# Third weight times output weight in unrounded fp32, spread up to the first block, with two banks for the group outputs

## What was changed

The operands of `w34` are no longer split: `w3` and `w_out` are loaded as they are, as fp32, and one unrounded fp32 matmul stands in place of three fp32r ones. All eight tiles of `w3` have a place of their own. The first piece is issued before the scores of slot 0, the other 31 are spread over slots 0 to 22. The loads move with them, X The splits of the `w12` tiles move from slots 21 to 29 to slots 13 to 29. The running sums of the decay move to the place of the first `w12` tiles, which are loaded later. Up to slot 19 the group outputs alternate between banks `O` and `U`.

```diff
--- before.py
+++ after.py
@@ -54,11 +54,13 @@
...
     SLOTS = GROUPS + 2
-    W_SLOT, W_END, B_SLOT = 2, 22, 23
+    B_SLOT = 23
...
-        return range((s - W_SLOT) * 8 // 5, (s - W_SLOT + 1) * 8 // 5) if W_SLOT <= s < W_END else range(0)
+        if s < 0:
+            return range(1)
+        return range(1 + s * 31 // B_SLOT, 1 + (s + 1) * 31 // B_SLOT) if s < B_SLOT else range(0)
@@ -68,7 +70,7 @@
...
-    W12_SLOT = (21, 22, 23, 24, 25, 26, 28, 29)
+    W12_SLOT = (13, 15, 17, 19, 21, 25, 27, 29)
...
@@ -142,25 +144,19 @@
...
         probs, _ = at("probs", [P, 2, 896], F32)
-        pT, PT_AT = at("pT", [P, 2, 2, 1024], F32R)
+        pT, _ = at("pT", [P, 2, 2, 1024], F32R)
         assert place[0] <= nc.sbuf_usable_end, place[0]
...
-        cum, _ = at("cum", [HEADS, 4, S], F32, PT_AT)
-        cum_parts, _ = at("cum_parts", [HEADS, 2, S], F32R, PT_AT + 4 * 4 * S)
+        cum, _ = at("cum", [HEADS, 4, S], F32, W_AT)
+        cum_parts, _ = at("cum_parts", [HEADS, 2, S], F32R, W_AT + 4 * 4 * S)
...
-        w3T, w3_raw = [], []
-        for i in range(4):
-            place_i = W_AT + (2 + i) * TILE_B if i < 2 else XS_PLACE + (i - 2) * TILE_B
-            w3T.append(at(f"w3T{i}", [P, 2, FT, P], F32R, place_i)[0])
-            w3_raw.append(at(f"w3_raw{i}", [P, FT * P], F32, place_i + HALF_B)[0])
-        wout, _ = at("wout", [P, FT, 2, DM], F32R, W_AT + 4 * TILE_B)
-        wout_raw, _ = at("wout_raw", [P, FT, 2, DM], F32, W_AT + 4 * TILE_B)
+        w3T = [at(f"w3T{i}", [P, FT, P], F32, W_AT + 2 * TILE_B + i * HALF_B)[0] for i in range(FT)]
+        wout, _ = at("wout", [P, FT, DM], F32, W_AT + 6 * TILE_B)
         w34, _ = at("w34", [P, FT, 2, DM], F32R, W_AT + FT * TILE_B)
@@ -197,10 +193,8 @@
...
-        wout_in = [sem(f"wout_in{i}") for i in range(2)]
-        wout_hi, wout_lo = sem("wout_hi"), sem("wout_lo")
-        w3_in = [sem(f"w3_in{i}") for i in range(4)]
-        w3T_hi, w3T_lo = sem("w3T_hi"), sem("w3T_lo")
+        wout_in = [sem(f"wout_in{i}") for i in range(4)]
+        w3_in = [sem(f"w3_in{i}") for i in range(FT)]
         w34_ps, w34_hi, w34_lo = sem("w34_ps"), sem("w34_hi"), sem("w34_lo")
@@ -236,6 +230,14 @@
...
+        def o_bank(s):
+            return U if s % 2 == 1 and s < B_SLOT - 3 else O
+        def o_free(s):
+            return evacs_to(s - 2 if s < B_SLOT - 2 else s - 1)
         def v_parts(x):
@@ -271,28 +273,32 @@
...
             def load_w3(n):
-                if n >= 4:
-                    sp.wait_ge(w34_ps, n - 3)
-                sp.dma_start(w3_raw[n % 4][:, :], w3t[n]).then_inc(w3_in[n % 4], 16)
+                sp.dma_start(w3T[n][:, :, :].rearrange("p f n -> p (f n)"), w3t[n]).then_inc(w3_in[n], 16)
+            def load_wout(i):
+                sp.dma_start(wout[:, 2 * i:2 * i + 2, :],
+                             w_out[2 * i * P:(2 * i + 2) * P, :].rearrange("(i p) n -> p i n", p=P)).then_inc(wout_in[i], 16)
...
             load_qk(0)
+            load_w3(0)
+            load_wout(0)
             load_qk(1)
             load_v(0)
-            sp.wait_ge(parted, 2)
+            load_wout(1)
...
                 for part in range(2):
+                    sp.wait_ge(parted, part + 1)
                     sp.dma_start(kb[64 + part:65 + part, h, :].bitcast(F32),
                                  cum_parts[h:h + 1, part, :].bitcast(F32)).then_inc(cum_in[h], 16)
-                sp.dma_start(wout_raw[:, 4 * h:4 * h + 4, LO, :],
-                             w_out[h * DM:(h + 1) * DM, :].rearrange("(i p) n -> p i n", p=P)).then_inc(wout_in[h], 16)
-                load_w3(h)
+                load_wout(2 + h)
+            load_w3(1)
             sp.dma_start(cum_dram.rearrange("h a s -> h (a s)"),
@@ -302,23 +308,24 @@
...
                     load_v(p + 1)
-                if s in (0, 1):
+                if s < FT - 2:
                     load_w3(s + 2)
...
                     sp.dma_start(g_col[:, :], g).then_inc(g_in, 16)
-                if s in (4, 5):
-                    load_w12(s - 4)
+                if s in (9, 10):
+                    sp.wait_ge(cum_saved, 16)
+                    for h in range(2):
+                        sp.wait_ge(cum_in[h], 32)
+                    load_w12(s - 9)
                 if grp == 2 and p + 1 < PAIRS:
...
                     load_cum(2 * p + 2)
-                for n in w34_ends(s):
-                    if n + 4 < FT:
-                        load_w3(n + 4)
-                if s in (17, 21):
-                    sp.wait_ge(w34_ps, FT if s == 21 else 6)
-                    for t in range(4, FT) if s == 21 else (2, 3):
+                if s in (12, 17, 22):
+                    sp.wait_ge(w34_ps, {12: 4, 17: 6, 22: FT}[s])
+                    for t in {12: (2, 3), 17: (4,), 22: (5, 6, 7)}[s]:
                         load_w12(t)
@@ -485,15 +492,15 @@
...
                 pe.wait_ge(pT_lo, units_to(s))
-                if s >= 1:
-                    pe.wait_ge(x_ready, evacs_to(s - 1))
+                if s >= 2:
+                    pe.wait_ge(x_ready, o_free(s))
                 flat = pT[:, s % 2, :, :]
...
                             c0 = kt * P + 64 * side
-                            mm = pe.matmul(ps[:, O, side * P:(side + 1) * P].rearrange("p (a n) -> p a n", a=2),
+                            mm = pe.matmul(ps[:, o_bank(s), side * P:(side + 1) * P].rearrange("p (a n) -> p a n", a=2),
                                            vv[:, p % 2, kt, side * P:(side + 1) * P], flat[:, :, c0:c0 + 64],
...
@@ -511,21 +518,23 @@
...
                 if quarter == 0:
-                    pe.wait_ge(w3T_lo, n + 1)
+                    pe.wait_ge(w3_in[n], 16)
                     if n >= 2:
...
                 for fb in range(2 * quarter, 2 * quarter + 2):
-                    if n == 0:
-                        pe.wait_ge(wout_lo, fb + 1)
-                    for x, (a, b) in enumerate(PASSES):
-                        mm = pe.matmul(ps[:, Y + n % 2, :], w3T[n % 4][:, a, fb, :], wout[:, fb, b, :],
-                                       start=(fb == 0 and x == 0), stop=(fb == FT - 1 and x == 2))
+                    if n == 0 and fb % 2 == 0:
+                        pe.wait_ge(wout_in[fb // 2], 16)
+                    mm = pe.matmul(ps[:, Y + n % 2, :], w3T[n][:, fb, :], wout[:, fb, :],
+                                   start=(fb == 0), stop=(fb == FT - 1))
                 if quarter == 3:
...
                 if j == 0:
+                    if n == 0:
+                        pe.wait_ge(x_ready, evacs_to(B_SLOT - 4))
                     if n == TAIL_STEP:
@@ -571,6 +580,8 @@
...
+            for w in w34_pieces(-1):
+                w34_piece(w)
             for s in range(SLOTS):
@@ -670,16 +681,7 @@
...
                     act.activation(act_T[64 * side:64 * side + 64, p % BATCH_PAIRS, tok:tok + n],
-                                   ps[64 - 64 * side:128 - 64 * side, O, c0:c0 + n], ACT.Copy).then_inc(o_copied, 1)
-            def w3T_hi_part(n):
-                act.wait_ge(w3_in[n % 4], 16 * (n // 4 + 1))
-                act.activation(w3T[n % 4][:, HI, :, :].rearrange("p f n -> p (f n)"), w3_raw[n % 4][:, :],
-                               ACT.Copy).then_inc(w3T_hi, 1)
-            def wout_hi_part(i):
-                act.wait_ge(wout_in[i // 4], 16)
-                act.activation(wout[:, i, HI, :], wout_raw[:, i, LO, :], ACT.Copy).then_inc(wout_hi, 1)
+                                   ps[64 - 64 * side:128 - 64 * side, o_bank(s), c0:c0 + n], ACT.Copy).then_inc(o_copied, 1)
@@ -687,15 +689,8 @@
...
-                for i in range(2 * s, 2 * s + 2) if s < 4 else ():
-                    wout_hi_part(i)
-                if s in (0, 2, 4, 6):
-                    w3T_hi_part(s // 2)
                 for n in w34_ends(s - 1):
                     w34_hi_part(n)
-                for n in w34_ends(s - 2):
-                    if n + 4 < FT:
-                        w3T_hi_part(n + 4)
@@ -703,8 +698,6 @@
...
                 act.wait_ge(x_ready, evacs_to(batches_for(c)))
-                if c == 0:
-                    act.wait_ge(w34_ps, FT)
                 if c >= 2:
@@ -784,16 +777,11 @@
...
                     b_piece(m)
-                if s == 1:
-                    act.wait_ge(cum_saved, 16)
-                    for h in range(2):
-                        act.wait_ge(cum_in[h], 32)
                 if 1 <= s <= GROUPS:
...
                     head_q(1)
-                if s < B_SLOT:
+                if s <= B_SLOT:
                     weights(s)
@@ -900,24 +888,14 @@
...
                     c0 = P * side if grp == 2 else 0
-                    ins = dve.tensor_tensor(x, ps[rows, O, c0:c0 + n], x, ALU.add)
+                    ins = dve.tensor_tensor(x, ps[rows, o_bank(s), c0:c0 + n], x, ALU.add)
                     ins.then_inc(x_part if grp == 2 else x_ready, 1)
...
                         dve.wait_ge(x_part, 2 * p + side + 1)
```

(17 more changed lines are left out.)

## What the kernel has to compute

```python
cum = np.cumsum(np.log(np.clip(f, 1e-4, 1.0)), axis=-1)
scores = q @ k.T / np.sqrt(D) + cum[:, None] - cum[None, :]     # 32 heads, 576 x 64, causal
attn = softmax(scores) @ v
x = attn as [2304 tokens, 512]
x = ((x @ w1) * (x @ w2)) @ w3 @ w_out       # 512 -> 1024 -> 1024 -> 512
x = x / rms(x) * rms_g
out = (silu(x @ w_gate) * (x @ w_val)) @ w_out2   # 512 -> 1536 -> 512
```

## Where the time went without the edit

| | before |
|---|---|
| median of 3 runs | 1028.44 us (1028.11 to 1029.95) |
| profiled execution, time | 1028.72 us |
| its span | 1026.8 us |
| TensorE busy | 988.6 us (96%) |
| VectorE busy | 498.7 us (49%) |
| ScalarE busy | 429.0 us (42%) |
| GpSimd busy | 242.7 us (24%) |
| mean granted clock of TensorE | 0.995 |

### Its profile

One profiled execution on the slowest core, in us unless ns is written; L12 is line 12 of the kernel. 1 busy time (PEld: TensorE's weight loads), 2 busy tenths in 40 slices (PEclk: granted clock), 3 DMA queues, 4 the chain that ended last, 5 costly groups with the idle time before them and its releaser, 6 DMA issues.

```text
span 1026.8 us, 17335 instructions
## 1 busy us (share of the span) xinstructions
PE 988.6 (96%) x6506; PEld 937.8 (91%) x6506; DVE 498.7 (49%) x1220; ACT 429.0 (42%) x1025; POOL 242.7 (24%) x326
## 2 busy tenths in 40 slices
PE   3889889999999999999999999999999999999998
PEld 2777789999999999999999999999999999999997
DVE  7877777667676766754566643211212212112111
ACT  4765657556555656643344442211312212112111
POOL 6455635554454444417100000000000000000000
PEclk9999989999999999999999999999999999999999
DMA  7423321111111121003002310100100100100001
GB/s 279 148 94 119 132 72 48 64 63 60 34 58 64 63 63 63 1 21 94 11 15 89 103 42 1 32 1 1 31 0 0 31 0 0 31 0 17 14 0 31
DMA packets 23787, 51.06 MB, mean 50 GB/s; under 512 B 2092, under 2 KB 11308, under 8 KB 23720
## 3 DMA queue, kind: packets, MB, share of 16 engines
q1 hardware_dynamic: 23720, 50.19, 14.6%
HBM read 45.30 MB, written 4.87 MB: 49 GB/s over the span
## 4 chain that ended last, share of the span: by engine, by line
PE 90%; DVE 4%; ACT 3%; issue 2%; DMA 1%; SPq 0%; DVEq 0%; ACTq 0%
PE ps L601 29%; PE ps L539 19%; PE ps L611 15%; PE ps L554 9%; PE ps L480 4%; PE ps L506 3%; PE ps L466 3%; PE ps L521 3%; PE ps L458 2%; PE ps L496 2%; DVE probs L874 1%; ACT pT L662 1%; ACT probs L652 1%; ACT wtile L702 1%; DMA wout_raw<-w_out 1%
## 5 line engine op out<-in xcount | busy, mean ns | idle before, releaser
L601 PE MATMUL ps<-xc,wtile 128*128 128x384 f32 x1728 | 311.1, 336 | 0.0
L601 PEld LDWEIGHTS ps<-xc,wtile 128*128 128x128 f32 x1728 | 301.6, 188 | 5.1
L539 PE MATMUL ps<-xs,wtile 128*128 128x256 f32 x1728 | 230.9, 287 | 4.3 <-DVE xs L946 3.5
L539 PEld LDWEIGHTS ps<-xs,wtile 128*128 128x128 f32 x1728 | 216.5, 192 | 6.1 <-DVE wtile L940 3.7
L1068 DVE TENSOR_TENSOR prod_c<-ps,prod_c 128x384 f32<-128x384 f32 x72 | 40.2, 558 | 293.3 <-PE ps L601 293.3
L611 PE MATMUL ps<-wod,uc 128*128 128x512 f32 x648 | 160.6, 393 | 0.0
L611 PEld LDWEIGHTS ps<-wod,uc 128*128 128x128 f32 x648 | 120.5, 188 | 23.5 <-DVE uc L1071 1.3
L386 POOL TENSOR_SCALAR probs<-probs,row_inv 128x128 f32<-128x128 f32 (+2 forms) x144 | 81.9, 580 | 220.7 <-DVE row_inv L884 220.6
L652 ACT ACTIVATE probs<-probs,row_min 128x128 f32<-128x128 f32 (+2 forms) x144 | 84.1, 585 | 87.1 <-DVE row_min L874 86.1
L554 PE MATMUL ps<-us,w 128*128 128x256 f32 x864 | 116.0, 283 | 0.4 <-DVE us L1000 0.4
L818 ACT ACTIVATE prod_c<-ps 128x384 f32<-128x384 f32 x72 | 35.4, 492 | 180.4 <-PE ps L601 180.4
(11 more groups left out here) (84 smaller groups left out, 1070.6 us busy)
## 6 DMA issues: line engine op xcount, KB each, us to landing
qk_raw<-qk SPq DMA_DIRECT2D x32, 608.0 KB, 3.9
w_raw<-w_gv SPq DMA_DIRECT2D x12, 512.0 KB, 3.5
v_raw<-v_l SPq DMA_DIRECT2D x16, 320.0 KB, 4.3
out<-act_T SPq DMA_DIRECT2D x18, 256.0 KB, 2.7
w_raw<-w3t SPq DMA_DIRECT2D x8, 512.0 KB, 5.0
w_raw<-w SPq DMA_DIRECT2D x8, 512.0 KB, 5.4
wo_raw<-wo SPq DMA_DIRECT2D x12, 256.0 KB, 2.6
wout_raw<-w_out SPq DMA_DIRECT2D x2, 1024.0 KB, 6.8
```

What stands on the lines that cost most here:

```text
L539: mm = pe.matmul(ps[:, up_bank(n), j * CB:(j + 1) * CB], up_w(t, a, j, kt), xs[:, c % 2, b, kt, :], start=(kt == 0 and x == 0), stop=(kt = ...
L601: mm = pe.matmul(ps[:, slot + j, 0:CC], up_w(t, a, j, kt), xc[:, b, kt, :], start=(kt == 0 and x == 0), stop=(kt == KT - 1 and x == 2))
```

## A guess before measuring

The prediction took TensorE, 96% busy, to bound the kernel, with the change acting in the first 160 us. Its terms, 10.2 - 10 - 2 - 9 - 4 = -15 us, gave 1013 us, between 1005 and 1023 us.

## On the chip

Change in run time: -1.5%.

| | before | after |
|---|---|---|
| median | 1028.79 us (4 runs, 1028.11 to 1029.95) | 1014.55 us (4 runs, 1012.42 to 1014.93) |
| ratio, 95% interval | | 0.9853 (0.9838 to 0.9867) |
| span of the profiled execution | 1026.8 us | 1012.1 us |
| TensorE busy | 988.6 us | 992.5 us |
| VectorE, ScalarE busy | 498.7, 429.0 us | 487.0, 417.2 us |

What follows compares the result with a forecast made beforehand.

Steps and rivals of the forecast that it cites:

- 10.2 us more work on TensorE: Weight product: 64 unrounded matmuls of 512 columns take 55.0 us against 44.8 us for 192 rounded ones, 10.2 us more.
- a second PSUM bank for the group outputs: TensorE's waits of 6.9 and 3.8 us for the single output bank go back by a whole slot, saving 10 us.
- 2 at the start: Before slot 2's scores: 4.3 us from output-weight splitting goes, 1.5 MB more loads precede the decay rows; net gain 2 us.
- 9 at the first block: Between 120 and 160 us: spread splits and activations not waiting for the weight product save 9 of 11 us.
- 4 for stalls behind the splits: Slots 0 to 8: small stalls behind the other splits go, saving another 4 us, an estimate.
- the other ground of the forecast: First block, 120 to 160 us: activations no longer wait for the weight product; shares the 9 us with the spread splits.
- The forecast's way to a slower time: Attention chain holds slots; bank only moves the wait, 10 us work and 3 us later start paid: about 1034 us; slower 0.07.

## Review

### Why the forecast of 1013 us came true, and what its terms were worth

The forecast was 10.2 us more work on TensorE, minus 10 us for a second PSUM bank for the group outputs, 2 at the start, 9 at the first block (the first gated layer, which begins in slot 23; a slot is one group's share of TensorE's attention work) and 4 for stalls behind the splits. The sum was right (14.2 us measured, 15 forecast), and that was luck in good part: of its five terms only the one at the start was near what the runs showed. The splits were worth some 12 us and not 4; the bank 3 to 5 and not 10; the first block gained 4.1 us that had been paid for in the slots before it, and not 9; and the added work on TensorE had its right length, but was not paid in full. The errors cancelled.

The main cause of the 14.2 us is that `w3` and `w_out` need no splitting. In the kernel before VectorE and ScalarE made 16 high and 16 low parts in slots 0 to 13; they work in a fixed order, so a low part, on average 1.0 us for a tile of `w_out` and 1.4 us for one of `w3`, delays the masking that the next scores wait for. With all else as in the changed kernel and only this split work put back, writing to places that no matmul reads, the kernel took 1027.5 us beside 1030.6 for the kernel before, a gain of 0.30% in place of 1.47%: some 12 us were gone, and TensorE waited 12.7 us for VectorE's row minimum where it had waited 3.3. The forecast gave this 4 us, with part of the 2 us at the start. That was one of its two largest errors: the waits for the bank were booked on the bank, although the add that frees it stands on the same crowded VectorE.

The price on TensorE was sized rightly. Two unrounded matmuls of 512 columns take 1.72 us of the chain, 0.86 us each, against 0.70 us for three fp32r passes; 64 of them are 55 us against 44.8. The Trainium skill (FP8 and Floating Point Precision, TensorE Precision Notes) says true FP32 takes four passes through the array; the trace agrees roughly, with 0.86 us against 0.233 us of one fp32r pass, 3.7 times. But work on TensorE was worth less than its length here. With half of this product left out, 27.5 us of matmuls, the span fell by 5.6 us only: under TensorE lies the chain of one group through VectorE, ScalarE and GpSimd, and TensorE waited 11.2 us for the row minimum there in place of 3.3. The lower clock that came with the gaps (mean 0.93 up to 125 us in place of 0.97) took up to 5 us of it, by an estimate from these means. So the 10 us were in good part paid out of gaps; how large that part is, no run shows, since none had the shorter matmuls without the splits.

The second bank was mis-sized too, at 10 us. The waits for it did go entirely. Yet with the second bank added alone to the kernel before it gave 5.2 us (ratio 0.9950, 0.9934 to 0.9966), as 3.8 us came back as waits for the masking and 2.2 as others on VectorE; with this bank alone taken out of the changed kernel, the loss was 3 to 4 us (1018.1 us; span 1015.9 against 1012.1).

The start gained 3.0 us up to the scores of slot 2, for the 2 forecast: the first scores came at 12.1 us in place of 10.8, behind the first tile of `w3` and the first half of `w_out`, which were loaded ahead of the decay rows (the DMA share from 5 to 10 us was 1.02 in place of 0.37; that this is the cause was not tested alone), but the masking of slot 1 no longer waited for output weights to arrive and be split. In the chain of the kernel before these stand in front of the scores of slot 2 (start us, us, what):

```profile
9.52 5.73 DMA wout_raw<-w_out
15.27 0.64 ACT wout L682
15.94 1.78 DVE wout L919 x2
18.08 1.21 DVE w3T L915
19.29 0.47 DVE probs L874
20.53 2.74 PE ps L458 x8
23.26 2.72 PE ps L521 x6
```

The last two rows are a gain that the forecast had no term for. These scores took 1.53 us after the change, and six matmuls of the weight product take 1.40 us later on, so up to 2.5 us of the gain in slots 2 to 12 come from TensorE working at its full pace by then. That is an estimate from these rows; with the split work put back the scores took 1.52 us too, so it is not the splits'.

The 9 us at the first block were 4.1, and net of what they cost nothing that the times show. Between the scores of slots 22 and 32 the kernel before took 62.4 us and the changed one 58.3. The spread splits of `w12` moved the loss and did not save it: from slot 16 on VectorE was so full (4.97 us busy from 80 to 85 us) that TensorE stalled and the granted clock fell. In the timeline of the kernel after a piece of `qb` and a split of `w12` (`wtile`) stand in front of the masking (start us, us, engine, line, operation):

```profile
81.75 1.47 DVE L842 SCALAR_TENSOR_TENSOR qb<-qk_raw,qa 64x640 fp32r<-64x640 f32 x1
83.14 1.21 DVE L911 TENSOR_TENSOR wtile<-w_raw,wtile 128x1024 fp32r<-128x1024 f32 x1
84.28 0.54 DVE L862 CUSTOM_DVE_ANT_1 probs<-ps,masks 128x384 f32<-128x384 f32 x1
85.58 0.47 PE L465 MATMUL ps<-ka,qa 128*128 128x512 f32 x1 [1.78 <-DVE row_min L862]
```

and the windows behind it (us, busy time of TensorE, of its weight loads, of VectorE, ScalarE and GpSimd, then granted clock, DMA share, GB/s):

```profile
86.00:88.00 2.00, 2.00 (x9) 1.65 (x8) 1.35 (x5) 1.10 (x5) 1.15 (x2) 0.62 0.04 17
88.00:90.00 2.00, 2.00 (x4) 0.68 (x3) 1.11 (x5) 0.87 (x2) 1.92 (x4) 0.53 0.00 0
```

With these splits back in slots 21 to 29 the kernel took 1013.6 us (ratio 0.9840, 0.9817 to 0.9863), no slower: slots 12 to 22 took 43.5 us in place of 49.0, and slots 22 to 32 took 62.6, no less than in the kernel before. So the spreading alone gave the 4.1 us, and the other ground of the forecast, that the first block's activations no longer wait for the weight product, gave nothing that this stretch shows. The forecast's way to a slower time, that the attention chain holds the slots and the new work is paid in full, had the chain right and the payment wrong: a chain that holds the slots leaves gaps for the work.

The parts do not add up: the bank alone gives 5.2 us, all the rest alone 12, both 14 to 15. Each removes some of the other's waits: of the 10.7 us for the bank 3.8 went without a second bank, when the splits went. The new order of the loads was not run alone.

### What to carry to other kernels

Where TensorE has gaps, an unrounded and longer matmul that needs no prepared operands can be cheaper than a shorter one whose operands are split on engines in a fixed order: count the operations that it takes away in front of the one that the next matmul waits for. A wait named after one buffer is worth that wait only if the engine behind it is not the one that holds the next wait as well; ask what would have ended the wait a moment later. Moving work between slots of an engine that is full in both gained nothing here. And a sum that comes out right says little of its terms: test the largest ones alone.

### What the runs showed of the hardware that was not expected

The granted clock reads 1.00 from the first microsecond, but the first matmuls run at half their later pace. The scores of slot 2 took 2.74 us of the chain in the kernel before, at 20.5 us and after a stall of 4.3 us, and the same eight matmuls of slot 12 took 1.34 us. In the changed kernel the records of the leading piece's two matmuls took 3.59 us together, and the next piece 1.72 us of the chain:

```profile
8.11 3.59 PE L527 MATMUL ps<-wout,w3T 128*128 128x512 f32 x4 [8.11 <-DMA wout<-w_out]
```

```profile
12.84 1.72 PE ps L527 x4
```

So the matmuls at the start had the pace of the lower of the two levels, 1.2 GHz, in both, as far as the pace tells, and which work met it depended on when TensorE first had something to do. The Trainium skill (TensorE: Matmul & The Clock Gate, What's actually happening) says that the default state is throttled and activity releases it; the pace of these matmuls agrees, but the clock column of this profile does not show it at the start.

In the changed kernel the granted clock was 0.62 at 86 to 88 us and 0.53 at 88 to 90 us, after TensorE had stalled from about 83.8 to 85.6 us, and back at 1.00 from 90 us. The eight records of the weight product there took 4.74 us of the chain in place of 3.43 to 3.51.
